# Weight remainders in quarters, and another order on ScalarE and VectorE, in a recurrence that runs beside two gated layers

## What was changed

The remainder of each weight slice is taken by four GpSimd instructions over a quarter of the columns each. The roundings of first-layer slices stand before the hidden read of their place and not at its end; those of places 4 and 5 are done in place 6. The second bonus of the next step stands behind the hidden read of place 7. In place 5 the raise of level 32 stands before the remainder of the gate, and the rounding of the gate stands between the two copies of turned keys.

```diff
 def fill_lo(n):
     pool.wait_ge(s_whi, n + 1)
-    nc.gpsimd.tensor_tensor(slice_part(n, 1), slice_raw(n), slice_part(n, 0).bitcast(fp32),
-                            ALU.subtract).then_inc(s_wlo, 1)
+    size = (WS1 if n < NF1 else WS2) // NPIECE        # NPIECE = 4
+    for j in range(NPIECE):
+        part = slice(j * size, (j + 1) * size)
+        last = nc.gpsimd.tensor_tensor(slice_part(n, 1)[:, part], slice_raw(n)[:, part],
+                                       slice_part(n, 0)[:, part].bitcast(fp32), ALU.subtract)
+    last.then_inc(s_wlo, 1)
...
 # VectorE
-    if n:
+    if n and i != TOP:
         gate_lo(n - 1)
...
     elif i <= TOP:
         for x in range(2):
             raise_level(s, x, i)
+        if n and i == TOP:
+            gate_lo(n - 1)
...
 # ScalarE
+def fills_at(s, i):
+    m = NPLACE * s + i - 6
+    if i in (TOP - 1, TOP):
+        return ()
+    return range(max(m - 2 if i == TOP + 1 else m, 0), min(m + 1, NF1))
...
-    if n:
+    if n and i != TOP + 1:
         gate_hi(n - 1)
+    for m in fills_at(s, i):
+        fill_hi(m)
...
     elif i == 7 and s + 1 < NSTEP:
         bonus(s + 1, 0)
-        if s:
-            bonus(s + 1, 1)
...
     if n is not None:
         hidden_read(n)
     if i == TOP:
-        for x in range(2):
-            take_turned(s, x)
+        take_turned(s, 0)
+        if n is not None:
+            gate_hi(n)
+        take_turned(s, 1)
     elif i == 7:
+        if s and s + 1 < NSTEP:
+            bonus(s + 1, 1)
         for x in range(2):
             take_y(s, x)
         if s == 0:
             bonus(1, 1)
-    m = NPLACE * s + i - 6
-    if m == 2:
-        fill_hi(2)
-        fill_hi(3)
-    elif 0 <= m < NF1 and m != 3:
-        fill_hi(m)
```

More of the change, by code:

```diff
@@ L44 @@
 NLATE = 2
+NPIECE = 4
 NMIX = NPLACE * (NSTEP - 1)
```

## What the kernel has to compute

```python
for t in range(S):
    cur = np.einsum('bhd,bhe->bhde', u[None] * kt, vt)
    y[:, :, t] = np.einsum('bhd,bhde->bhe', rt, state + cur)
    state = wt[:, :, :, None] * state + np.einsum('bhd,bhe->bhde', kt, vt)
...
h = x @ w_in                                  # 384 -> 2048
x = (h * np.clip(h + 3.0, 0.0, 6.0) / 6.0) @ w_out
...
return ((x @ w_a) * (x @ w_b)) @ w_out2       # 384 -> 1536 -> 384
```

## The kernel as it stood

| what | value |
|---|---|
| time, median of 3 runs (lowest to highest) | 1020.28 us (1019.7 to 1023.29) |
| profiled execution: time, span | 1021.68 us, 1019.8 us |
| busy: TensorE, VectorE, ScalarE, GpSimd | 985.3, 461.1, 359.9, 120.9 us |

### Profiler output for the unedited kernel

How to read it: one execution, slowest core, us unless ns; L and a number is a source line. 1 busy time by engine, 2 the same in 40 slices (tenths; PEclk the granted TensorE clock), 3 DMA queues, 4 the chain that set the end, 5 groups by cost and what they waited for, 6 DMA issues and landing times.

```text
span 1019.8 us, 24524 instructions
## 1 busy us (share of the span) xinstructions
PE 985.3 (97%) x10904; PEld 848.8 (83%) x10904; DVE 461.1 (45%) x795; ACT 359.9 (35%) x658; POOL 120.9 (12%) x129
## 2 busy tenths in 40 slices
PE   5789899999999999999999999999999999999998
PEld 4688789888888888888999988888888888888886
DVE  6677777877677644333435322222222232222221
ACT  1545535354443524333435422222221222221222
POOL 2345330201202002000004420000000000000000
PEclk9689999999999999999999999999999999999999
DMA  6463222323121010000004200000000000000000
GB/s 209 133 203 101 67 83 81 86 58 93 55 80 46 27 54 1 1 1 1 1 2 138 93 1 1 31 1 1 31 1 1 31 0 1 31 1 1 31 1 31
DMA packets 17543, 46.16 MB, mean 45 GB/s; under 512 B 2336, under 2 KB 3360, under 8 KB 17440
## 3 DMA queue, kind: packets, MB, share of 16 engines
q1 hardware_dynamic: 17152, 44.21, 13.7%
q10 hardware_dynamic: 288, 0.40, 0.1%
HBM read 38.70 MB, written 4.72 MB: 43 GB/s over the span
## 4 chain that ended last, share of the span: by engine, by line
PE 87%; DVE 5%; issue 3%; ACT 2%; POOL 2%; DMA 0%; ACTq 0%; DVEq 0%; POOLq 0%
PE h_ps L477 47%; PE acc_ps L493 32%; PE att_ps L394 4%; DVE rkwd L567 1%; POOL rkwd L348 1%; PE att_ps L404 1%; DVE rkwd L584 1%; PE att_ps L379 1%; ACT rkwd L677 1%; DVE X L594 1%; DVE A L553 1%; DMA rkwd<-rkw_in 0%; PE att_ps L444 0%; PE att_ps L428 0%; ACT G L761 0%
## 5 line engine op out<-in xcount | busy, mean ns | idle before, releaser
L477 PE MATMUL h_ps<-XH,W_rest 128*128 128x512 f32 x720 | 231.3, 389 | 0.0
L493 PE MATMUL acc_ps<-G,W 128*128 128x384 f32 (+1 forms) x1008 | 218.7, 361 | 0.0
L477 PE MATMUL h_ps<-XH,W 128*128 128x384 f32 (+1 forms) x672 | 210.2, 372 | 0.0
L616 DVE TENSOR_TENSOR G<-act,G 128x512 fp32r<-128x512 f32 (+1 forms) x184 | 130.5, 709 | 167.6 <-ACT G L761 167.4
L493 PEld LDWEIGHTS acc_ps<-G,W 128*128 128x128 f32 x1008 | 182.3, 189 | 17.3
L761 ACT ACTIVATE G<-act 128x512 fp32r<-128x512 f32 (+1 forms) x184 | 109.4, 594 | 195.0 <-PE acc_ps L493 95.1
L611 DVE TENSOR_TENSOR act<-act,h_ps 128x512 f32<-128x512 f32 x72 | 49.5, 688 | 282.1 <-ACT act L750 282.1
L477 PEld LDWEIGHTS h_ps<-XH,W_rest 128*128 128x128 f32 x720 | 135.1, 188 | 28.1
L750 ACT ACTIVATE act<-h_ps 128x512 f32<-128x512 f32 x72 | 43.1, 598 | 278.0 <-PE h_ps L477 278.0
L477 PE MATMUL h_ps<-X_lo,W_rest 128*128 128x512 f32 x360 | 140.0, 389 | 0.0
L477 PEld LDWEIGHTS h_ps<-XH,W 128*128 128x128 f32 x672 | 126.2, 191 | 14.1
(11 more groups left out here) (51 smaller groups left out, 639.5 us busy)
## 6 DMA issues: line engine op xcount, KB each, us to landing
rkwd<-rkw_in SPq DMA_DIRECT2D x47, 384.0 KB, 3.3
rkwd<-v_in SPq DMA_DIRECT2D x16, 384.0 KB, 3.1
W_raw<-w_in SPq DMA_DIRECT2D x16, 384.0 KB, 4.7
W_rest_raw<-w_in SPq DMA_DIRECT2D x10, 576.0 KB, 3.7
out<-X SPq DMA_DIRECT2D x18, 256.0 KB, 2.2
X<-Y SPq DMA_DIRECT2D x16, 72.0 KB, 2.6
W_first_raw<-w_in SPq DMA_DIRECT2D x2, 576.0 KB, 4.2
rkwd<-rkw_in ACTq DMA_DIRECT2D x1, 384.0 KB, 4.9
```

Source lines behind the costliest of these rows:

```text
L477: last = nc.tensor.matmul(h_ps[i][:, 0:w], weights(second, f, wp, half * DM + k * P), X_lo[:, k, STARTS[t]:STARTS[t] + w] if xp else XH[:, ...
L493: last = nc.tensor.matmul(acc_ps[:, k, 0:w], weights(second, f, wp, at + k * P), G[buffer(n)][:, gp, 0:w], start=(f == 0 and p == 0), stop ...
L616: nc.vector.tensor_tensor(g[:, 1, 0:w], act_sb[buffer(n)][:, 0:w], g[:, 0, 0:w].bitcast(fp32), ALU.subtract).then_inc(s_glo, 1)
```

## Timing with the edit

Change in run time: -1.0%.

The changed kernel took 1010.1 us (median of 4 runs, 1009.09 to 1011.83); the kernel before took 1020.95 us in the runs beside it (1019.7 to 1023.29). The ratio is 0.9896, with a 95% interval of 0.9874 to 0.9918: about 10.9 us, or 1.0%, faster. The profiled execution took 1009.18 us, its span is 1007.3 us.

What follows compares the result with a forecast made beforehand. From about 230 us TensorE never waits, so only its own work counts; before that it idles 30 us. Start -3, steps 1 to 4 -6 and price +3 sum to -6 us: 1014.5 us, between 1009 and 1020.

Steps and rivals of the forecast that it cites:

- the direction: Whole kernel: faster by over 0.5% with chance 0.55, within 0.5% with 0.36, slower with 0.09.
- the middle of the sum: Whole kernel: the terms -3, -6 and +3 us sum to -6 us, giving 1014.5 us.
- The start: Start of step 1: decays some 2.6 us sooner, remainder in quarters holds VectorE about 0.5 us at most; 3 us gained.
- Steps 1 to 4: Steps 1 to 4: raises held less, gate and odd y sooner; 5 us gained, plus a microsecond for the clock.
- 1 us for the clock: Steps 1 to 4: a microsecond gained from the low clock after gaps, beside the 5 us credited there.
- The price: Second turned-keys copy after gate rounding: updates wait some 0.7 us; 2 us lost in steps 5 to 7, 1 in 3 and 4.
- The bonus: Steps 1 to 4: second bonus no longer before the hidden read, so gate and odd y come some 1.5 us sooner.
- The way to the other side: VectorE waits for a quarter every raise, early gains shrink to 2 us, gaps cost 0.9 us in seven steps: 1024.5 us.

## Afterwards

### Why the direction and the range were right and the middle of the sum too small

**The main cause.** The kernel became 10.9 us faster because two holds on one chain were taken away together: late decays, and raises held by whole remainders. Through steps 1 and 2 TensorE follows VectorE's raises, and those follow GpSimd's decays. Before, GpSimd did the second weight remainder ahead of the decays of step 1 (decays from 45.31 us), and a raise that met a whole remainder waited for it (2.48 us instead of 0.95 us). With the remainders made whole again in the changed kernel the time was 1016.18 us, and with the roundings of the weights put back late it was 1015.98 us: by the ratios to the kernel before, either one takes back over 6 of the 10.6 us. With the remainders in quarters and nothing else the kernel took 1016.9 us, less than before by 3.2 us (medians) or 3.9 us (ratio); the other reorderings with quarters but late roundings (those 1015.98 us) add almost nothing to that, so of the reorderings it is the early rounding that the quarters need.

Why they need each other shows at the second hidden tile, before which TensorE needs the level-2 raise of step 1. It starts at 57.44 us before, at 57.39 us with quarters alone (the raise is quick, but the decays are late), at 56.61 us with the reorderings alone (the decays are early, but the raise is held), and at 52.84 us with both. Three kernels that have both up to there started it at 52.84, 53.00 and 55.06 us, so a single profile is good to some 2 us, but all three are ahead of the rest. The total times don't show this extra by themselves: the ratios of quarters alone and of the reorderings alone, 0.9962 and 0.9960, multiply to 0.9922 against 0.9896 for the whole change, which is 2.7 us more with some 3 us of uncertainty. From the second hidden tile on the two simply add up: to the start of step 3 (140.48 us before, 135.31 us with quarters alone, 134.60 us with the reorderings alone, 126.89 us with both) either one gains another 5 us and both gain 9 us. In that stretch the raises took 1.6 us and the remainders of the gates 3.3 us less of VectorE's time; which share of the 9.0 us each brought is not shown.

**The start: right mechanism, and about the right size.** The prediction put 3 us on earlier decays and a raise that is held for a quarter instead of a remainder. The decays start 3.3 us sooner (2.6 us were forecast), and the second hidden tile starts 4.6 us sooner, or 2.4 us by the slowest of the three profiles.

**Steps 1 to 4: the term that was too small.** The prediction credited 5 us here and 1 us for the clock, because TensorE's idle time there was only some 11 us. Between the second hidden tile and the start of step 3 alone the lead grows from 4.6 us to 13.6 us, that is by 9 us (8.2 to 9.6 us in the three profiles). Idle time was the wrong ceiling: in this stretch TensorE was idle for 7.1 us before, less than the gain, and 2.6 us after, so half of the gain came out of its busy time, which fell from 76.0 to 71.4 us for the same work. Where an engine follows another, part of its busy time is stretched waiting: from 57.44 to 66 us TensorE was busy throughout, but at a granted clock of 0.68.

**The clock: a sign, not the cause.** The granted clock of the profiled executions rose from 0.986 to 0.997 on average and TensorE was busy 7.5 us less, which invites the reading that the clock gave back most of the gain. When 27 extra products were put into TensorE's waits between 33 and 56 us in the kernel before, its mean clock rose from 0.990 to 0.994, near the changed kernel's 0.995 over its runs; the higher level of 2.4 GHz was back between 48 and 50 us and stayed (1.00 from 50 to 70 us, where the kernel before had 0.67 and then 0.85), and the kernel took 1021.88 us, no less than the kernel before. The raise it waits for still ran from 53.46 us for 2.48 us, and from the second hidden tile to step 3 TensorE's busy time fell by 2.0 us while its idle time rose by 1.8 us. What the Trainium skill says in "TensorE: Matmul & The Clock Gate" (section "Part 1: The HAM clock gate"), that the clock follows how busy the array has been, agrees with the filled kernel; it doesn't follow that time is to be had there. This is shown with the two holds in place; whether a low clock would cost time once they are gone was not tried.

**The price: right, a little small.** The prediction said that TensorE would wait some 0.7 us per step for the second copy of turned keys, because it now stands behind the gate's rounding, which waits for the projection: 3 us in all. The trace of the changed kernel shows 0.5 to 0.63 us in each of steps 1 to 7, 4.0 us in all, so also in steps 1 and 2, where the prediction counted nothing; with both copies put first again the waits are gone and the kernel took 1006.11 us, by the ratios 3.6 us less than as changed. From the first scores of step 3 to the end of the recurrence the kernel takes 227.8 us before, 228.9 us as changed and 225.0 us with both copies first: the rest of the change gained some 3 us there too, and the price ate it up. So this one piece of the change is a loss, and without it the change would be worth 14 us.

**The bonus: a real but unsharp part.** The prediction let gate and odd y (the outputs that VectorE copies out) come 1.5 us sooner in each of steps 1 to 4. With both bonuses ahead of the hidden read again the kernel took 1012.72 us: 3.4 us more by the ratios, while in the profiles the recurrence ended 1.9 us later. TensorE had waited 3.3 us for odd y after 60 us before the change. The intervals of the two kernels overlap, so the size is not sharp.

**The way to the other side** that the prediction named, a wait for a quarter at every raise, did not come: the longest raise took 1.50 us, and three early raises of step 1 took 0.99, 1.26 and 1.08 us beside decays or remainders. In the four other kernels with quarters the longest took 1.50 us too.

**Left open.** The raise of level 32 ahead of the gate's remainder, and the roundings of places 4 and 5 that are put off to place 6, were not tried by themselves, and no kernel had only the quarters and the early roundings.

### What to carry to other kernels

Where two engines hold each other up, look at the operation that arrives second: cutting a long off-path instruction into pieces shortens that hold, but a piecewise instruction also finishes later, so whatever the same engine owes the critical path must be put ahead of it. Take idle time of the busiest engine as the ceiling of a gain only where its clock is full (here half of a 9 us gain came out of busy time); follow the chain on the engines that feed it instead. Before a copy is moved behind an operation that waits, ask which product needs the copy next.

### What the runs showed of the hardware

- A VectorE operation with two SBUF inputs and a GpSimd remainder hold each other for a whole instruction: a raise took 2.48 us instead of 0.95 us beside a remainder of 1.8 us, and a pair of remainders took 4.32 us instead of 3.60 us. The sums of states, which take one operand from PSUM, ran at their usual 1.49 us for eight beside remainders. The Trainium skill states this in "SBUF — State Buffer" (section "Who interferes with whom"): an operation with two SBUF inputs contends with a GpSimd operation that reads SBUF, and the second one blocks until the first is done; the traces agree.
- A quarter is not a quarter of the time. A whole remainder takes 1.80 us at the least and a quarter 0.583 us; four in a row took 2.24 us undisturbed, and up to 3.8 us beside a busy VectorE. GpSimd's busy time rose from 120.9 to 141.2 us.
- Filling TensorE's waits with 27 matmuls raised its mean granted clock from 0.990 to 0.994 and here bought no time (1021.88 us against 1020.08 us).
